# Expert layers of a mixture-of-experts kernel in row tiles of 128, with each expert's weights split once

## The diff under test

- `RT`, the rows of an expert tile, goes from 256 to 128, and the number of tiles from 19 to 31. The last layer keeps groups of 256 rows (`FR`), with buffers of its own (`gT`, `uT`).
- In both expert layers the rows are the stationary operand and 512 weight columns move. The hidden layer therefore comes out with rows on partitions; ScalarE applies the relu into `h_rows`, TensorE transposes it (`turn_hidden`), ScalarE copies it out twice (`hT_hi`, `hT_all`), and GpSimd subtracts (`hT_lo`). The rows `xT` are treated in the same way. VectorE and ScalarE did the subtraction and the copy straight from PSUM before.
- SyncE loads every expert's weights once, in order of experts, in 4 chunk buffers. VectorE makes both parts (for expert 0's first layer ScalarE and GpSimd do, during gating) in a ring of two for each layer, and refills a place of the ring once TensorE has gone past the last tile of the expert that held it. TensorE reads the tile's expert number into a register and addresses the ring through it.
- TensorE's order is turn_hidden(j), first_layer(j+1), turn_rows(j+2), second_layer(j). ScalarE copies the output rows and issues the store itself.

```diff
-RT = 256
+RT = 128
+FR = 256
...
+        raw = sb("raw", [P, 4, 1024])
+        w1_hi = sb("w1_hi", [P, 2, KC * F], F32R)
+        w1_lo = sb("w1_lo", [P, 2, KC * F], F32R)
+        w2_hi = sb("w2_hi", [P, 2, FC * DM], F32R)
+        w2_lo = sb("w2_lo", [P, 2, FC * DM], F32R)
...
@@ SyncE
-            sp.wait_ge(s_texp, 1)
-            expert_weights(0)
-            with sp.Fori(1, TILES) as j:
-                expert_weights(j)
+            def expert_weights(e):
+                for c in range(4):
+                    if e:
+                        sp.wait_ge(s_w2, 4 * (e - 1) + c + 1)
+                    sp.dma_start(raw[:, c, :], w1_pd[e, :, c, :]).then_inc(s_raw[c], 16)
+                for c in range(4):
+                    sp.wait_ge(s_w1, 4 * e + c + 1)
+                    sp.dma_start(raw[:, c, :].rearrange("p (k n) -> p k n", k=2),
+                                 w2_pd[e, :, 2 * c:2 * c + 2, :]).then_inc(s_raw[c], 16)
+
+            sp.wait_ge(s_gladd, 4 * PAIRS + 2)
+            for e in range(E):
+                expert_weights(e)
...
@@ GpSimd
+            def rows_low(j):
+                pool.wait_ge(s_xa, 2 * j + 2)
+                pool.tensor_tensor(xT_lo[:], xT_all[:], xT_hi[:].bitcast(F32), ALU.subtract).then_inc(s_xl, 1)
+
+            def hidden_low(j):
+                for half in range(2):
+                    part = slice(4 * half, 4 * half + 4)
+                    pool.wait_ge(s_hta, 4 * j + 2 * half + 2)
+                    pool.tensor_tensor(hT_lo[:, part, :], hT_all[:, part, :], hT_hi[:, part, :].bitcast(F32),
+                                       ALU.subtract).then_inc(s_htl, 1)
...
             for j in range(TILES):
+                hidden_low(j)
+                if j + 2 < TILES:
+                    rows_low(j + 2)
+                if j + 3 < TILES:
+                    pool.wait_ge(s_xp, j + 3)
+                    gather_rows(j + 3)
...
@@ TensorE
+            def turn_rows(j):
+                pe.wait_ge(s_xin, 16 * j + 16)
+                for c in range(KC):
+                    mm = pe.transpose(xt_bank[:, c * P:(c + 1) * P], x_in[:, c * P:(c + 1) * P], ident)
+                mm.then_inc(s_xp, 1)
+
+            def turn_hidden(j):
+                for half in range(2):
+                    pe.wait_ge(s_h, 2 * j + half + 1)
+                    for f in range(4):
+                        fc = 4 * half + f
+                        mm = pe.transpose(ht_bank(half)[:, f * P:(f + 1) * P], h_rows[:, fc * P:(fc + 1) * P], ident)
+                    mm.then_inc(s_htp, 1)
+
+            def expert_of(j):
+                return pe.value_load(tile_expert[0:1, bass.ds(j, 1)], min_val=0, max_val=E - 1)
+
+            def slot_of(w, e, at):
+                return w[:, bass.ds(e % 2, 1), at:at + 512].rearrange("p a n -> p (a n)")
+
+            def first_layer(j, e):
+                pe.wait_ge(s_xl, j + 1)
+                pe.wait_ge(s_w1, 4 * e + 4)
+                for half in range(2):
+                    for kc in range(KC):
+                        at = kc * F + half * 512
+                        mm = split_matmul(h_bank(half), xT_hi[:, kc, :], xT_lo[:, kc, :],
+                                          slot_of(w1_hi, e, at), slot_of(w1_lo, e, at), kc == 0, kc == KC - 1)
                     mm.then_inc(s_hp, 1)
...
+            def second_layer(j, e):
+                pe.wait_ge(s_htl, 2 * j + 2)
+                pe.wait_ge(s_y, j + 1)
+                pe.wait_ge(s_w2, 4 * e + 4)
+                for fc in range(FC):
+                    at = fc * DM
+                    mm = split_matmul(y_bank, hT_hi[:, fc, :], hT_lo[:, fc, :],
+                                      slot_of(w2_hi, e, at), slot_of(w2_lo, e, at), fc == 0, fc == FC - 1)
+                mm.then_inc(s_l2, 1)
+
+            def experts(j, more):
+                e = expert_of(j)
+                e_next = expert_of(j + 1)
+                turn_hidden(j)
+                first_layer(j + 1, e_next)
+                if more:
+                    turn_rows(j + 2)
+                second_layer(j, e)
...
@@ ScalarE
+            act.wait_ge(s_gladd, 4 * PAIRS + 2)
+            for c in range(4):
+                act.wait_ge(s_raw[c], 16)
+                act.copy(w1_hi[:, 0, c * F:(c + 1) * F], raw[:, c, :]).then_inc(s_whi, 1)
...
+            def hidden_rows(j):
                 for half in range(2):
+                    act.wait_ge(s_hp, 2 * j + half + 2)
+                    act.activation(h_rows[:, half * 512:(half + 1) * 512], h_bank(half), ACT.Relu).then_inc(s_h, 1)
+
+            def hidden_copy(j):
+                for half in range(2):
+                    act.wait_ge(s_htp, 2 * j + half + 1)
+                    part = slice(4 * half, 4 * half + 4)
+                    src = ht_bank(half).rearrange("p (f r) -> p f r", f=4)
+                    act.copy(hT_hi[:, part, :], src).then_inc(s_hta, 1)
+                    act.copy(hT_all[:, part, :], src).then_inc(s_hta, 1)
+
+            def store_rows(j):
+                act.wait_ge(s_l2, j + 2)
+                if not isinstance(j, int) or j:
+                    act.wait_ge(s_yst, 16 * j)
+                act.copy(y_rows[:], y_bank).then_inc(s_y, 1)
+                act.wait_ge(s_y, j + 2)
+                act.dma_start(moe_pd[bass.ds(j, 1)].rearrange("a p n -> p (a n)"), y_rows[:]).then_inc(s_yst, 16)
+
+            def experts(j, more):
+                hidden_copy(j)
+                hidden_rows(j + 1)
+                if more:
+                    rows_copy(j + 2)
+                store_rows(j)
...
@@ VectorE
+            def split_chunk(hi, lo, c, width, loads, count, ready):
+                dve.wait_ge(s_raw[c], 16 * loads)
+                dve.tensor_copy(hi, raw[:, c, 0:width]).then_inc(s_whi, 1)
+                dve.wait_ge(s_whi, count)
+                dve.tensor_tensor(lo, raw[:, c, 0:width], hi.bitcast(F32), ALU.subtract).then_inc(ready, 1)
...
+            dve.wait_ge(s_texp, 3)
+            expert_w2(0)
+            expert_w1(1)
+            expert_w2(1)
+            for e in range(2, E):
+                dve.wait_ge(s_hp, tiles_through(0, e - 2))
+                expert_w1(e)
+                dve.wait_ge(s_l2, tiles_through(1, e - 2))
+                expert_w2(e)
```

More of the change, by code:

```diff
@@ L183, in cluster_attention_moe_ffn @@
         attn.close()
[L184 to L199, removed]
+        raw = sb("raw", [P, 4, 1024])
[3 more added lines that the diff above has]
+        w2_lo = sb("w2_lo", [P, 2, FC * DM], F32R)
+        f_hi = [w[:, n, 0:KC * G] for n in range(2) for w in (w1_hi, w2_hi)]
+        f_lo = [w[:, n, 0:KC * G] for n in range(2) for w in (w1_lo, w2_lo)]
+        assert KC * G == GC * DM and KC * G <= KC * F and F == 1024 and DM == 512
         s_ident = sem("identity_loaded")
@@ L254, in cluster_attention_moe_ffn @@
         s_texp = sem("tile_experts_ready")
[L255 to L258, removed]
+        s_raw = [sem(f"raw_loaded{c}") for c in range(4)]
+        s_whi = sem("weight_high_parts_ready")
+        s_w1 = sem("w1_chunks_ready")
+        s_w2 = sem("w2_chunks_ready")
+        s_fw = sem("ffn_chunks_ready")
         s_xin = sem("x_in_loaded")
         s_xp = sem("xT_in_psum")
-        s_xh = sem("xT_high_ready")
+        s_xa = sem("xT_copied")
         s_xl = sem("xT_low_ready")
[L263 to L267, removed]
+        s_hp = sem("h_in_psum")
+        s_h = sem("h_rows_ready")
+        s_htp = sem("hT_in_psum")
+        s_hta = sem("hT_copied")
+        s_htl = sem("hT_low_ready")
+        s_l2 = sem("tiles_through_w2")
+        s_y = sem("y_copied")
         s_yst = sem("y_stored")
-        s_yfree = sem("y_buffer_free")
         s_ffree = sem("out_buffer_free")
-        s_fraw = [sem(f"ffn_raw_loaded{c}") for c in range(2)]
-        s_fh = sem("ffn_high_parts_ready")
-        s_fl = sem("ffn_low_parts_ready")
         s_gat = [sem(f"rows_gathered{t}") for t in range(2)]
@@ L392, in xp_bank, with h_bank, ht_bank @@
             return ps[:, half, :]
[L394 to L398, removed]
+        xt_bank = ps[:, 0, :]
+        y_bank = ps[:, 1, :]
+        def h_bank(half):
+            return ps[:, 2 + half, :]
+        def ht_bank(half):
+            return ps[:, 4 + half, :]
         def ffn_bank(gc, i):
@@ new lines, in _ @@
+            sp.wait_ge(s_gladd, 4 * PAIRS + 2)
+            for e in range(E):
+                expert_weights(e)
+            for i, w in enumerate((ffn_w1, ffn_w2, ffn_w3)):
+                w_pd = w.rearrange("(c p) n -> p c n", p=P)
+                for c in range(KC):
+                    if i == 0:
+                        sp.wait_ge(s_w2, 4 * (E - 1) + c + 1)
+                    else:
+                        sp.wait_ge(s_fw, 4 * (i - 1) + c + 1)
+                    sp.dma_start(raw[:, c, 0:G], w_pd[:, c, :]).then_inc(s_raw[c], 16)
@@ L498, in _ @@
+            for c in range(GC // 2):
+                sp.wait_ge(s_fw, 4 * 2 + c + 1)
```

(156 more changed lines are left out.)

144 lines of the change are left out of this document (55 added, 89 removed).

## The program it belongs to

```python
B, H, S, D = 2, 8, 768, 64          # attention gives x: 1536 tokens x 512
N, D, E, F = 1536, 512, 8, 1024     # tokens, model width, experts, hidden width
...
top2 = np.argpartition(-noisy_logits, 2, axis=1)[:, :2]
...
for e in range(E):
    for k in range(2):
        mask = top2[:, k] == e
        if not mask.any():
            continue
        h = np.maximum(x[mask] @ w1[e], 0.0)
        out[mask] += top2_w[mask, k, None] * (h @ w2[e])
...
h = np.maximum(np.maximum(x @ w1, x @ w2), x @ w3)   # w1..w3: 512 x 768
return h @ w_out                                     # 768 x 512
```

## Where the time went without the edit

| what | value |
|---|---|
| median of 3 runs (lowest to highest) | 1071.62 us (1071.06 to 1072.6) |
| span of the profiled execution | 1070.5 us |
| TensorE (PE) busy | 969.8 us, 91% |
| VectorE (DVE) busy | 643.5 us, 60% |
| ScalarE (ACT) busy | 509.8 us, 48% |
| GpSimd (POOL) busy | 181.3 us, 17% |
| low-part split of expert weights, DVE L1283, x152 | 186.0 us, 1225 ns each |
| high-part split of expert weights, ACT L959, x152 | 158.7 us, 1046 ns each |
| loads of `raw`, 512 KB each | x152 |
| chain that ended last | PE 70%, DVE 10%, DMA 9%, issue 6% |

### Profiler output for the unedited kernel

One profiled execution on the slowest core, in us unless ns is written; L12 is line 12 of the kernel. 1 busy time (PEld: TensorE's weight loads), 2 busy tenths in 40 slices (PEclk: granted clock), 3 DMA queues, 4 the chain that ended last, 5 costly groups with the idle time before them and its releaser, 6 DMA issues.

```text
span 1070.5 us, 19796 instructions
## 1 busy us (share of the span) xinstructions
PE 969.8 (91%) x6613; PEld 890.6 (83%) x6613; DVE 643.5 (60%) x1055; ACT 509.8 (48%) x937; POOL 181.3 (17%) x214
## 2 busy tenths in 40 slices
PE   5899899899898179999999999999999499999998
PEld 4788788788887179898999989899888399999997
DVE  4888878888886766565666666566656433233322
ACT  3677677676675255454555444455455211111111
POOL 2232232233232001111111010111110301110100
PEclk9999999999999579999999999999999699999999
DMA  5122122122100396666676666666764401110100
GB/s 119 31 52 53 44 51 51 44 49 54 44 1 16 114 314 215 216 217 229 221 235 222 216 220 222 216 235 221 211 192 181 137 21 59 59 49 10 59 20 20
DMA packets 133207, 132.21 MB, mean 124 GB/s; under 512 B 58176, under 2 KB 103360, under 8 KB 133184
## 3 DMA queue, kind: packets, MB, share of 16 engines
q1 hardware_dynamic: 125488, 105.70, 31.9%
q0 software_dynamic: 7696, 26.22, 7.3%
HBM read 115.64 MB, written 16.25 MB: 123 GB/s over the span
## 4 chain that ended last, share of the span: by engine, by line
PE 70%; DVE 10%; DMA 9%; issue 6%; ACT 2%; POOL 2%; SPq 0%; DVEq 0%; ACTq 0%; POOLq 0%
PE ps L761 16%; PE ps L763 16%; PE ps L762 16%; PE ps L678 5%; PE ps L704 5%; DMA x_in<-x,row_token 5%; DMA expert_out<-y_sb 3%; PE ps L661 2%; PE ps L641 2%; PE ps L754 2%; PE ps L668 1%; PE ps L651 1%; PE ps L670 1%; PE ps L652 1%; DVE probsT_lo L1174 1%
## 5 line engine op out<-in xcount | busy, mean ns | idle before, releaser
L1283 DVE TENSOR_TENSOR w_lo<-raw,w_hi 128x1024 fp32r<-128x1024 f32 x152 | 186.0, 1225 | 110.8 <-ACT w_hi L959 110.7
L959 ACT CAST w_hi<-raw 128x1024 fp32r<-128x1024 f32 x152 | 158.7, 1046 | 90.8 <-PE ps L763 86.5
L761 PE MATMUL ps<-xT_hi,w_hi 128*128 128x256 f32 x608 | 174.2, 287 | 5.5 <-ACT hT_hi L986 3.5
L762 PE MATMUL ps<-xT_lo,w_hi 128*128 128x256 f32 x608 | 173.9, 286 | 0.0
L763 PE MATMUL ps<-xT_hi,w_lo 128*128 128x256 f32 x608 | 173.8, 286 | 0.0
L761 PE MATMUL ps<-xT_hi,ffn_w_hi 128*128 128x256 f32 x432 | 123.5, 286 | 3.5 <-DVE xT_lo L1352 1.8
L761 PEld LDWEIGHTS ps<-xT_hi,w_hi 128*128 128x128 f32 x608 | 118.7, 195 | 6.9 <-ACT hT_hi L986 3.6
L762 PE MATMUL ps<-xT_lo,ffn_w_hi 128*128 128x256 f32 x432 | 123.0, 285 | 0.0
L763 PE MATMUL ps<-xT_hi,ffn_w_lo 128*128 128x256 f32 x432 | 122.9, 285 | 0.0
L761 PE MATMUL ps<-w_hi,hT_hi 128*128 128x512 f32 x304 | 120.1, 395 | 0.0
L762 PEld LDWEIGHTS ps<-xT_lo,w_hi 128*128 128x128 f32 x608 | 118.7, 195 | 0.7
(11 more groups left out here) (161 smaller groups left out, 1914.0 us busy)
## 6 DMA issues: line engine op xcount, KB each, us to landing
raw<-in_moe_w SPq DMA_DIRECT2D x152, 512.0 KB, 3.6
expert_out<-y_sb POOLq DMA_DIRECT2D x19, 512.0 KB, 3.4
qk<-in_q SPq DMA_DIRECT2D x32, 192.0 KB, 3.0
f_raw<-in_ffn_w SPq DMA_DIRECT2D x3, 1536.0 KB, 6.5
qk<-in_k SPq DMA_DIRECT2D x16, 192.0 KB, 3.2
vals<-in_v SPq DMA_DIRECT2D x16, 192.0 KB, 2.8
x<-x_pair SPq DMA_DIRECT2D x8, 384.0 KB, 2.7
out<-y_sb SPq DMA_DIRECT2D x6, 512.0 KB, 2.7
```

Of the source, the lines that this page charges most:

```text
L761: pe.matmul(dst, a_hi, b_hi, start=first, stop=False)
L762: pe.matmul(dst, a_hi, b_lo, start=False, stop=False)
L959: act.copy(w_part(0, c), raw[:, c, :]).then_inc(s_split_a, 1)
L1283: dve.tensor_tensor(w_part(1, c), raw[:, c, :], w_part(0, c).bitcast(F32), ALU.subtract).then_inc(s_split_d, 1)
```

## Measured

Faster: a run takes 4.5% less time than it did.

| what | before | after |
|---|---|---|
| median (lowest to highest) | 1071.34 us (1068.12 to 1072.6) | 1023.41 us (1021.88 to 1023.9) |
| span of the profiled execution | 1070.5 us | 1022.1 us |
| PE busy | 969.8 us | 909.7 us |
| DVE busy | 643.5 us | 527.4 us |
| ACT busy | 509.8 us | 427.3 us |

The ratio is 0.9546 with a 95% interval of 0.9526 to 0.9566: 48 us faster.

What follows compares the result with a forecast made beforehand. The prediction took TensorE to set the pace in the expert stage: 1071.6 us, less 65 for the tiles and 8 for the start, plus 19 given back, makes 1018 us, range 997 to 1058.

Steps and rivals of the forecast that it cites:

- TensorE's sum per tile: Expert stage: a 128-row tile takes TensorE 12.2 us, 31 tiles 378 us against 443 us, 65 us less.
- The moving shape: Expert tiles: 24 + 24 matmuls of 512 columns, 11.0 us, where 256 rows had 96 of 256 and 48 of 512.
- The weights split once: Expert stage: weight splits shrink from 19 tiles' worth to 8 experts' worth; they did not set the end, only the start gains.
- The start: Start of the expert stage: first expert loaded and half split during gating, worth perhaps 8 us.
- What was given back per tile: Expert tiles: register reads with operand addressing, and the hidden rows' turn-around, together cost 0.6 us a tile, 19 us.
- register reads: TensorE, each tile: reading two expert numbers into registers, which no row prices; shares the 0.6 us a tile.
- turn-around of the hidden rows: Between turn_hidden(j) and second_layer(j): about 5 us, covered by about 6.7 us of other work, little to spare when GpSimd is slowed.
- The transition to the last layer: Between expert stage and last layer: it keeps its length, no change.
- The sum: Whole kernel: 1071.6 - 65 - 8 + 19 = 1018 us; attention and last layer keep their length.

## Looking back

### Why the prediction was right, and which of its terms were off

The kernel went from 1071.3 to 1023.4 us, and the forecast was 1018 (997 to 1058). The main cause is that fewer rows go through the expert layers: 31 tiles of 128 are 3968 rows, 19 tiles of 256 are 4864. TensorE was dense, or nearly so, through the tiles of both kernels, at 12.29 and 23.32 us a tile, so 443 us of tiles became 381. With the tiles of the changed kernel raised to 38, which is 4864 rows again, it took 1111.1 us, 39 us more than the kernel before.

**TensorE's sum per tile.** The forecast was 12.2 us from the start-to-start distances of the old matmuls (0.23 us for 512 columns, 0.1 for a transpose). 12.29 us was measured. This step was right and carries the result.

**The moving shape.** The forecast named both shapes but did not say that the second makes the first possible. Tiles of 128 in the old kernel, with weights stationary in the first layer, took 1217.8 us: a matmul of 128 columns started every 0.112 us, where one of 256 starts every 0.120 us and one of 512 every 0.227 us. By this spacing a tile of 128 rows costs 16.6 us in that form, 31 of them 515 us, which is more than the 443 us before. The rest of the time lost in that run lies in waits for gathered rows (44.2 us), which come at least in part from GpSimd gathering only after a store has landed, and in a lower granted clock (0.95 from 500 to 700 us). In these expert layers the small row tile pays only when the rows are the stationary side and the weights move.

**The weights split once.** The forecast said that the splits did not set the end, and the run with 38 tiles agrees: VectorE's busy time fell by 116 us in the change, yet with equal rows no time was gained. A tile of 12.3 us with its own 4.2 MB would need about 340 GB/s (an estimate from 8 x 512 KB and the period), near the 348 GB/s of the busiest stretch before. So loading once is probably what lets 12.3 us hold, but no run tried weights loaded for each tile at that pace.

**The start.** The forecast was 8 us gained by loading and splitting expert 0's weights during gating; 8.7 us were lost. This is the term that failed. GpSimd's four subtractions of 128x1024 stretched four VectorE gating steps from 0.26 to between 2.0 and 2.3 us, 7.8 us in all. With these subtractions on VectorE after gating, the kernel took 1015.3 us. Four GpSimd subtractions put into the gating of the old kernel made it 1077.7 us, against 1072.0 for the old kernel beside it. Both runs point to GpSimd and VectorE excluding each other. The Trainium skill states this in "SBUF — State Buffer", section "SBUF: two separate sides": the pair of ports that both use is an exclusive lock for the whole instruction, and on VectorE's side it is taken by an operation in a 2-port mode, or by one with two SBUF inputs when the GpSimd operation reads SBUF. The traces agree: steps with two tensor inputs waited in both kernels, f32 TENSOR_SCALAR steps in the old one, and TENSOR_REDUCE stayed at 0.25 us between the held-up steps of the changed one.

The gain of 8 us was not to be had either, because TensorE did not wait for weights there. These lines of VectorE in the kernel before show it:

```profile
368.35 2.36 DVE L1283 TENSOR_TENSOR w_lo<-raw,w_hi 128x1024 fp32r<-128x1024 f32 x2
377.05 0.69 DVE L1290 TENSOR_TENSOR xT_lo<-ps,xT_hi 128x512 fp32r<-128x512 f32 x1 [0.16 <-ACT xT_hi L964]
```

The two weight chunks were split by 370.7 us, and the first expert matmul needs only the first of them. The low part of the gathered rows ended at 377.74 us, and the matmul started at 378.38 us. The profile puts its wait down to a weight copy of ScalarE that ended at about the same time, but that copy was of a later chunk. With the subtractions moved to VectorE after gating, the first expert matmul came at 379.1 us, again after the rows' low part. Counted from the start of the last gating step on VectorE (`picks`) it is 22.8 us, against 23.6 in the kernel before: 0.8 us gained, not 8.

**What was given back per tile.** The forecast set 0.6 us a tile, 19 us, for register reads and the turn-around of the hidden rows. Most tiles lost nothing: 12.29 against 12.2 us. Six more reads cost 1.85 us a tile, but two more cost nothing, so the two of the change were hidden behind queued matmuls. The Trainium skill's page "TensorE: Matmul & The Clock Gate" gives TensorE a queue of 64 instructions in the table at its head; that is in line with a sequencer which runs well ahead, and no run here shows the number. The turn-around was forecast at about 5 us, to fit with little to spare when GpSimd is slowed, and so it came out. It had 1.3 us to spare in the tile at 500 us. In six tiles VectorE's weight splits stretched the two GpSimd subtractions from 2.54 to 4.01 us, and these tiles took 0.44 us longer, 2.6 us in all. With the GpSimd work doubled every tile took 2.9 us more. The changed stage, 396.6 us, is 15.6 us above 31 x 12.29: 2.6 us in those six tiles, the rest at its ends, where TensorE starts at the lower clock level and the last tile waits 4.1 us for its low parts and then runs at that level again. The old stage, 456.2 us, was 13 us above 19 x 23.32: 7.9 us in its first tile, and 6.2 us in the 17 after it, most of it waits for gathered rows. So the forecast length of 378 + 19 = 397 us was met by another route, which is luck: 19 us were set for a cost in every tile, of which 2.6 us came in the middle of the stage, and the ends of the stage, which were not in the sum, made up for the rest. The old stage was also longer than the 443 us that it was compared with.

**The transition to the last layer.** The forecast kept its length; it grew by 2.1 us. Two semaphore increments stood behind a split that waits for its own steps, and TensorE waited 5.8 us there. With them moved ahead the wait fell to 1.7 us and the kernel took 1019.3 us. The rest of the transition got shorter by about 2 us.

**The sum.** Stage -59.6 (forecast -46), start +8.7 (forecast -8), transition +2.1 and last layer +0.4 (forecast 0): -48.4 us against -54. The terms that were off partly cancelled. A further version had the subtractions on VectorE and the increments early, and let the second layer begin after the first half of the hidden low parts. It took 1007.3 us, 0.937 of the time before.

### What to carry to other kernels

When rows are sorted by group and padded, count the padded rows: a smaller tile can pay if the rows are the stationary operand, so that the moving side keeps its 512 columns. Before work is moved to an idle GpSimd, look at what VectorE does in the same microseconds; here four short VectorE steps on a serial path each paid about a whole GpSimd subtraction. The same holds the other way round: VectorE's splits used up the slack of GpSimd's part of the turn-around. Before a gain is put on an idle stretch, find the operand that arrives last in it; the releaser that a profile names may only have ended at the same time. Put semaphore increments that only open a buffer ahead of any instruction that waits.

### What the hardware showed

- The distance between two fp32r matmuls, each with a new stationary operand, hardly fell below 256 moving columns: 0.112 us for 128, 0.120 us for 256, 0.227 us for 512.
- A GpSimd subtraction of 128x512 took 1.29 us alone and up to 2.3 us beside VectorE's weight splits; VectorE's copy of 128x1024 took 0.69 us alone and 1.78 us beside GpSimd.
- TensorE hid four reads of a register from SBUF per tile entirely; eight made a tile 1.85 us longer, 1.66 us of it issue time in the tile shown.
- After waits of 4.1 us TensorE ran at the lower clock level (granted clock 0.50, matmuls 0.43 us apart) for the next 12 to 14 matmuls, which made the wait dearer by 2.4 to 2.8 us (12 to 14 x 0.2 us).
